# Moving the second batch's value loads and sums, one weight split and two output stores in a fused attention and feed-forward kernel

**Trace summary.** One profiled execution on the slowest core, in us unless ns is written; L12 is line 12 of the kernel. 1 busy time (PEld: TensorE's weight loads), 2 busy tenths in 40 slices (PEclk: granted clock), 3 DMA queues, 4 the chain that ended last, 5 costly groups with the idle time before them and its releaser, 6 DMA issues.

```text
span 652.3 us, 8786 instructions
## 1 busy us (share of the span) xinstructions
PE 641.8 (98%) x3240; PEld 525.1 (80%) x3240; DVE 382.3 (59%) x673; ACT 207.1 (32%) x508; POOL 180.1 (28%) x248
## 2 busy tenths in 40 slices
PE   8899999999999999999999999999999999999998
PEld 5689777878888888878787888888888888888886
DVE  7976878664577423766665567732366653477510
ACT  4864353532344001454434134400122210144100
POOL 5842431424211111314323321111211122211110
PEclk9999999999999999999999999999999999999999
DMA  9562433143233434233112433242432234233301
GB/s 309 169 241 70 170 105 111 48 124 123 81 111 96 134 97 165 65 101 118 49 51 80 133 93 97 97 130 96 131 98 90 72 109 131 81 97 98 96 1 64
DMA packets 29850, 70.70 MB, mean 108 GB/s; under 512 B 8176, under 2 KB 10864, under 8 KB 29808
## 3 DMA queue, kind: packets, MB, share of 16 engines
q1 hardware_dynamic: 28080, 66.99, 32.3%
q10 hardware_dynamic: 1728, 3.15, 1.3%
HBM read 66.98 MB, written 3.15 MB: 108 GB/s over the span
## 4 chain that ended last, share of the span: by engine, by line
PE 91%; DVE 4%; issue 2%; POOL 1%; DMA 1%; ACT 1%; SPq 0%; DVEq 0%; POOLq 0%
PE mlp L346 22%; PE mlp L347 21%; PE mlp L348 21%; PE scores L457 3%; PE scores L456 3%; PE scores L458 3%; PE scores L289 2%; PE turns L308 2%; PE attn_out L457 2%; PE turns L457 2%; PE attn_out L458 2%; PE attn_out L456 2%; PE turns L456 2%; PE turns L458 2%; POOL probs L1036 1%
## 5 line engine op out<-in xcount | busy, mean ns | idle before, releaser
L755 DVE TENSOR_TENSOR w_lo<-w_raw,w_hi 128x1024 fp32r<-128x1024 f32 x108 | 150.0, 1393 | 90.9 <-POOL w_hi L1063 90.9
L346 PE MATMUL mlp<-x_hi,w_hi 128*128 128x512 f32 (+1 forms) x512 | 197.9, 387 | 0.0
L1063 POOL TENSOR_SCALAR w_hi<-w_raw 128x1024 fp32r<-128x1024 f32 x108 | 117.1, 1087 | 287.9 <-PE mlp L348 199.5
L347 PE MATMUL mlp<-x_lo,w_hi 128*128 128x512 f32 (+1 forms) x512 | 192.8, 377 | 0.0
L348 PE MATMUL mlp<-x_hi,w_lo 128*128 128x512 f32 (+1 forms) x512 | 192.8, 376 | 0.0
L346 PEld LDWEIGHTS mlp<-x_hi,w_hi 128*128 128x128 f32 x512 | 96.4, 188 | 20.0 <-issue 3.4
L348 PEld LDWEIGHTS mlp<-x_hi,w_lo 128*128 128x128 f32 x512 | 96.3, 188 | 17.9
L347 PEld LDWEIGHTS mlp<-x_lo,w_hi 128*128 128x128 f32 x512 | 96.5, 188 | 15.9
L1036 POOL TENSOR_SCALAR probs<-probs,row_inv 128x184 f32<-128x184 f32 x96 | 44.2, 478 | 84.4 <-DVE row_inv L795 84.4
L856 DVE SCALAR_TENSOR_TENSOR elem<-elem,s_col 128x512 f32<-128x512 f32 x48 | 43.4, 909 | 34.6 <-ACT elem L632 34.6
L346 PE MATMUL mlp<-hid_hi,w_hi 128*128 128x512 f32 x144 | 58.2, 404 | 0.0
(11 more groups left out here) (123 smaller groups left out, 788.8 us busy)
## 6 DMA issues: line engine op xcount, KB each, us to landing
w_raw<-in_w_up SPq DMA_DIRECT2D x60, 512.0 KB, 3.5
w_raw<-in_w_down SPq DMA_DIRECT2D x24, 512.0 KB, 3.5
w_raw<-in_w_down SPq DMA_DIRECT2D x24, 384.0 KB, 2.9
kT<-in_k_t SPq DMA_DIRECT2D x8, 400.0 KB, 5.8
qT<-in_q_t SPq DMA_DIRECT2D x12, 256.0 KB, 3.9
v_all<-in_v_t SPq DMA_DIRECT2D x8, 384.0 KB, 7.0
out<-elem ACTq DMA_DIRECT2D x12, 256.0 KB, 2.1
v_a<-in_v_win SPq DMA_DIRECT2D x12, 128.0 KB, 3.3
```

Of the source, the lines that this page charges most:

```text
L346: pe.matmul(acc, wh, hi, start=first, stop=False)
L347: pe.matmul(acc, wh, lo, start=False, stop=False)
L755: dve.tensor_tensor(w_lo[n % RING][:, :, :], w_raw[n % RING][:, :, :], w_hi[n % RING][:, :, :].bitcast(F32), ALU.subtract).then_inc(w_lo_r ...
L1063: pool.tensor_scalar(w_hi[n % RING][:, :, :], w_raw[n % RING][:, :, :], 1.0, 0.0, ALU.mult, ALU.add).then_inc(w_hi_ready, 1)
```

**Old kernel.**

| what | value |
|---|---|
| time of three runs | 653.45, 654.14, 654.15 us; median 654.14 us |
| profiled execution | 654.13 us, of which 652.3 us from its first to its last instruction |
| TensorE busy | 641.8 us (98% of the span), granted clock 1.00 |
| VectorE busy | 382.3 us (59%) |
| ScalarE busy | 207.1 us (32%) |
| GpSimd busy | 180.1 us (28%) |
| transfers | 70.70 MB, mean 108 GB/s |

**Computes.**

```python
# block, window = 32, 16;  nb = S // block
k_sum = k.reshape(B, H, nb, block, D).max(axis=3)
v_sum = v.reshape(B, H, nb, block, D).mean(axis=3)
scores_l = where(|i - j| < window, q @ k.T / sqrt(D), -1e9)
scores_s = q @ k_sum.T / sqrt(D) + log(block)
a = softmax(concatenate([scores_l, scores_s]))
attn = a @ concatenate([v, v_sum])                   # 1536 tokens x 512
xn = attn / rms(attn) * rms_g
x = (silu(xn @ w_gate) * (xn @ w_val)) @ w_out       # 512 -> 1536 -> 512
out = (s * relu(x @ w_in) ** 2 + b) @ w_out2         # 512 -> 2048 -> 512
```

**Patch.** The four loads of batch 1's values go into SP's list of the opening, behind the values of tile 2. The first two sums of batch 1 are made in VectorE's opening, and the other two at steps 1 and 3 of stage 1; the copy follows at step 4. The low part of slot 4 is made at step 5, that of slot 5 at step 14; in POOL's list the high part of slot 4 stands at step 4 and that of slot 5 stays at step 12. The stores of the tiles 0 and 2 of the last chunk are issued by SP, at the end of its list, in place of ScalarE.

```diff
-    VSUM_AT, V_TURN_AT = (14, 16, 18, 20), 41
+    FIRST_FULL = ((5, 4), (14, 5))
+    VSUM_AT, V_TURN_AT = (1, 3), 41
@@ sync
             load_v(2)
+            for j in range(NPAIR):
+                load_v_t(1, j)
             load_v(3)
             load_q(4)
             load_v(4)
             for n in range(RING, ALL_SLOTS):
                 load_slot(n)
-                if n == 5:
-                    for j in range(NPAIR):
-                        load_v_t(1, j)
...
+            for t in range(0, TILES, 2):
+                row = (NC - 1) * TC + t * P
+                sp.wait_ge(rows_dve, 2 * (NC - 1) + t // 2 + 1)
+                sp.dma_start(out[row:row + P, :], elem[t][:, :]).then_inc(stored[t], 16)
@@ scalar
                         copy_out(c, t)
-                        store(c, t - 1)
+                        if c + 1 < NC:
+                            store(c, t - 1)
                         store(c, t)
@@ vector, attention_steps
-                    if c == 0 and s == VSUM_AT[j]:
+                    if c == 0 and j > 1 and s == VSUM_AT[j - 2]:
                         sum_v(1, j)
@@ vector, opening
             w_low(2)
+            sum_v(1, 0)
             copy_pT(3, 2, PT)
             times_value(EARLY_PIECES[0])
...
             times_value(EARLY_PIECES[1])
+            sum_v(1, 1)
             add_eps(3)
@@ vector, stage 1
-                        if r == 1 and (c > 0 or n + AHEAD >= EARLY):
+                        if c == 0 and n < EARLY:
+                            for step, slot in FIRST_FULL:
+                                if step == 4 * n + r:
+                                    w_low(slot)
+                        elif r == 1:
                             w_low(SLOTS * c + n + AHEAD)
@@ gpsimd, stage 1
-                    if s < QUARTERS and s % 4 == 0 and (c > 0 or s // 4 + AHEAD >= EARLY):
+                    if c == 0 and s < 4 * EARLY:
+                        for step, slot in FIRST_FULL:
+                            if step - step % 4 == s:
+                                w_high(slot)
+                    elif s < QUARTERS and s % 4 == 0:
                         w_high(SLOTS * c + s // 4 + AHEAD)
```

**Forecast.** TensorE, busy nearly all the time, bounds the kernel; only its waits can gain. -0.83 (split) - 1.41 (sums leave) + 0.05 (sums' new places) + 0 (loads) - 0.05 (stores) = -2.24 us, from 654.14 to 651.9; range 651.0 to 653.2.

**Outcome.** The edit hardly moved the run time (-0.4%).

| | before | after |
|---|---|---|
| median | 653.77 us (653.43 to 654.15, 6 runs) | 651.08 us (650.90 to 651.51, 6 runs) |
| profiled execution | 654.13 us, span 652.3 | 650.99 us, span 649.2 |

The ratio is 0.996, with a 95% interval of 0.9947 to 0.9973: 1.8 to 3.5 us faster, at a forecast of 2.2.

A forecast was written before the change was run, and what follows sets the result against it.

The forecast's parts named there:

- The likeliest case: The forecast itself: both tile 4 waits on TensorE go, -2.24 us in all, to 651.9 us; chance 0.70.
- The split of slot 4: Low part moved from step 9 to 5: inversion at 62.29, TensorE's wait before tile 4's first transposition goes, 0.83 us.
- The up to 0.2 us that I thought might come back: Tile 4's third and fourth transpositions wait for the second inversion; up to 0.2 of the 0.83 us could return.
- The sums leave: Batch 1's sums leave steps 14 to 21: TensorE's wait before tile 4's sum over partitions goes, 1.41 us.
- Where the sums go: Sums at their new places on VectorE: second sum costs 0.05 us (0 to 0.15), stretch before tile 4's mask 0 (up to 0.3).
- The margin of 0.04 us: VectorE before tile 4's first mask: operations total 4.51 of 4.55 us, so the mask starts on time.
- The reading of that copy in the prediction: The copy of the 96 sums is held until POOL's high part ends, again about 0.65 us; reductions beside it cost nothing extra.
- The loads and the stores: Loads fit SP's gap and land by 37.2, cost 0; SP's last stores gain 0.05 us, bounds 0 and 0.3.
- only the second wait goes: Rival: the transposition waits as before, only the partition sum's wait goes; gain 1.41 us at most, 652.7 us; chance 0.13.
- taken over by another: Rival: next spread or tile 5's scores wait instead; gain 0.6 to 1 us or less, 653.3 to 654 us; chance 0.12.
- A bracket of over 0.3 us between 41 and 60 us: Sign on TensorE's timeline, a wait of over 0.3 us there, that was to show the prediction wrong.
- The slower case: Rival: opening's first sum blocked on an unlanded load, 1 us per us after 40.9; 5 us late gives 656.9; chance 0.03.

The follow-up runs named there:

- Experiment 2: The changed kernel with slot 4's low part back at step 9, slot 5's at step 13 and the stores back at ScalarE: 652.12 us, ratio to before 0.9982.
- Experiment 1: The kernel before with only slot 4's low part moved to step 5; sums, loads and stores at old places: 651.80 us, ratio 0.9971.
- experiments 5 and 6: 5: changed kernel plus one unused VectorE reduction at step 3, 651.54 us; 6: changed kernel with the copy of the sums at step 5, not 4, 651.14 us.
- Experiment 7: The changed kernel with slot 2's low part moved behind the first sum, copy and multiplication in VectorE's opening: 650.52 us, ratio to before 0.9955.
- experiment 3: The kernel before with only the change's two edits for the stores: 653.82 us, ratio 1.0003.
- experiment 4: The changed kernel with batch 1's four value loads back behind slot 5 in SyncE's list: 657.58 us, ratio to before 1.0057.

**Why the prediction was right.**

**The whole.** Forecast -2.24 us; the traces give -(0.86 + 1.40 + 0.11 + 0.07) = -2.44 without the lead, the runs a median of -2.69 beside 6 runs of before and -2.24 beside 13. The likeliest case came about. The time itself, 651.08 us, lies only 0.08 above the low end of the range, and 0.8 below the forecast of 651.9. Of that 0.8, 0.37 are the starting value (654.14 was the median of three runs; six gave 653.77), 0.2 the gain that was larger, and the rest is unexplained, within the scatter of the runs. That the time fell inside was in part luck; the mechanism doesn't rest on it.

**The split of slot 4.** Forecast 0.83, measured 0.86. The inversion came at 62.31 of the old clock for 62.29, and the transposition did not wait. The up to 0.2 us that I thought might come back for the second inversion did not: the three transpositions behind it have no wait either.

**The sums leave.** Forecast 1.41, measured 1.40, and 0.11 for the restart, which I had left out. Here the size was right and the reason incomplete. I gave this wait to the three sums. Experiment 2 shows that their leaving is enough. Experiment 1 shows that the split nearly is, too: I took slot 5's low part at its old time and its old 2.72 us, as a safe bound. About 1 us of an earlier start, from POOL, I had named as to spare; that the instruction would also be 1.0 us shorter, and its end 2.1 us earlier, I had not seen. The bound served the forecast of the whole, but not that of the parts: the expectation of experiment 1 put 0.9 to 1.2 us on the split, and it gives 2.1.

That instruction's length belongs with two rows of POOL. In the kernel before:

```profile
68.13 0.71 POOL L1026 COPY k_win<-kT 128x640 f32<-128x640 f32 x1
68.82 1.04 POOL L1063 TENSOR_SCALAR w_hi<-w_raw 128x1024 fp32r<-128x1024 f32 x1
```

and in the changed kernel:

```profile
66.44 0.72 POOL L1037 COPY k_win<-kT 128x640 f32<-128x640 f32 x1
67.13 2.03 POOL L1074 TENSOR_SCALAR w_hi<-w_raw 128x1024 fp32r<-128x1024 f32 x1
```

Before, VectorE's low part stood from 68.22 to 70.94 and did not end until 1.1 us after POOL's second instruction. In the changed kernel it ended after 1.71 us, 1.1 behind the first, and it was POOL's second that took 2.03 us. This goes with the place of slot 4's low part and not with chance: 2.72 us in all three kernels that make it at step 9, 1.71 in all seven that make it at step 5. Why VectorE is held twice in one order and once in the other the runs leave open.

**Where the sums go.** Forecast 0.05 and 0, measured nothing on TensorE. The margin of 0.04 us before the mask was real: in the changed kernel the mask has no idle time before it, and with one more sum the scores wait. What that margin hides is that 0.5 us of it is elastic, since the copy ends when POOL does (55.60 + 0.70 = 56.30; the high part, from 55.18, lasts 1.06). The reading of that copy in the prediction, which was weighed there with the Trainium skill's rule (SBUF, State Buffer, "Who interferes with whom"), is borne out by experiments 5 and 6: 0.20 us beside an idle POOL, 0.22 where it meets only the end of POOL's instruction, 0.70 where it meets most of it, and reductions of 0.94 us in both. Experiment 7 takes away a case in which POOL was held by a VectorE subtraction with two inputs; that this pair can meet is in the same section of the Trainium skill, and the trace agrees (1.77 against 0.81 us).

**The loads and the stores.** The four loads fit ahead of the next ones: SP issued those at 28.25, 0.6 before their old time, as everything. They landed 3.8 to 6.2 us after their issue, so by 34 us, with the first sum at 40.11. The stores gave 0.07 us in the profiled executions and nothing in the medians (experiment 3); the last store landed 2.0 us after its issue, not under 1.9.

**The rivals.** Neither "only the second wait goes" nor "taken over by another" came about: three short waits are all that TensorE has between 30 and 640 us. One of them shows that a sign in the prediction was badly chosen. A bracket of over 0.3 us between 41 and 60 us was to mean that it was wrong, but the kernel before has such a wait itself, 0.53 us for POOL at 41.23; in the changed kernel it is 0.54 at 40.62, untouched by the change, and experiment 7 is about it. The slower case did not come about, but experiment 4 made it, and its price was mis-sized: I had put 1 us per us of lateness. The idle time did cost that, 3.9 us for a wait of 3.83, and 2.3 us came on top for the lower clock, 1.6 us per us in all.

**What to carry to other kernels.**

When two moves both act on one wait, bound what each does to the inputs of the other before the gain is shared out; the same wait can be cleared twice, and is then paid once. In an engine whose list runs in order, a place without idle time may still be elastic if an instruction there is held by another engine, and the row to look at is the one whose duration differs from its like elsewhere. Where a stall of several us on TensorE is at stake, count the slower products behind it as well.

**What the runs showed of the hardware.**

- The granted clock of TensorE fell from 1.00 to 0.50 in one idle stretch of 3.83 us, with 0.76 as the mean of the us in which it fell, and was back at 1.00 some 5 us after work had begun. The waits of 1.26 us and less left it at 1.00.
- A VectorE copy of 96 columns in SBUF takes 0.20 us, and 0.70 when POOL is in the middle of a 128x1024 instruction; it ends 0.06 to 0.07 us behind POOL's in three traces. A VectorE subtraction of 128x1024 held a POOL scaling for 0.96 us (1.77 against 0.81 for a pair).
- The second load of keys of a launch, issued at 1.62 or 1.63 us in the executions compared here, let its reduction start at 7.39 us in the kernel before, 6.87 and 6.54 in two executions of the changed kernel and, in experiment 7,

```profile
5.74 0.95 DVE L766 TENSOR_REDUCE k_win<-kT 128x24 f32<-128x768 f32 x1 [0.75 <-DMA kT<-in_k_t]
```

  The trace of experiment 7 is 1.2 us ahead of the first one at 20 us, with nothing changed up to there, and this stays to the end. Two single traces of this kernel should be compared from behind this point.
